# Layer 2's down stages as seven block products, in an attention and two-layer kernel

**Profiler page.** How to read it: one execution, slowest core, us unless ns; L and a number is a source line. 1 busy time by engine, 2 the same in 40 slices (tenths; PEclk the granted TensorE clock), 3 DMA queues, 4 the chain that set the end, 5 groups by cost and what they waited for, 6 DMA issues and landing times.

```text
span 862.7 us, 16138 instructions
## 1 busy us (share of the span) xinstructions
PE 848.2 (98%) x6052; PEld 833.4 (97%) x6052; DVE 592.0 (69%) x731; ACT 477.1 (55%) x1002; POOL 467.1 (54%) x471
## 2 busy tenths in 40 slices
PE   7899999999999999999999999999999999999998
PEld 4788999999999999999999999999999999999998
DVE  4768766479567568655557777778677777577982
ACT  5887666544565635555544455464455554555451
POOL 3766498673688674388866368222187202386100
PEclk9999999999999999999999999999999999999999
DMA  8862222322222332222222222266622275423587
GB/s 283 283 215 81 68 74 61 88 62 73 64 73 73 57 97 62 73 74 74 74 62 61 74 68 74 69 176 213 225 75 74 78 217 189 158 74 98 182 257 244
DMA packets 109868, 100.93 MB, mean 117 GB/s; under 512 B 8544, under 2 KB 87520, under 8 KB 109792
## 3 DMA queue, kind: packets, MB, share of 16 engines
q1 hardware_dynamic: 92544, 84.04, 32.8%
q10 hardware_dynamic: 17248, 15.87, 5.5%
HBM read 80.48 MB, written 19.40 MB: 116 GB/s over the span
## 4 chain that ended last, share of the span: by engine, by line
PE 92%; ACT 4%; DVE 3%; issue 1%; POOL 1%; DVEq 0%; POOLq 0%; ACTq 0%
PE banks L859 30%; PE banks L860 30%; PE banks L861 30%; ACT probs L1187 3%; PE banks L825 1%; DVE probsT L1525 1%; PE banks L753 0%; PE banks L758 0%; DVE acts L1465 0%; DVE xc_lo L1656 0%; PE banks L843 0%; DVE h L1633 0%; ACT acts L1105 0%; DVE neg_max L1512 0%; DVE banks L1505 0%
## 5 line engine op out<-in xcount | busy, mean ns | idle before, releaser
L859 PE MATMUL banks<-xc_hi,w_hi 128*128 128x384 f32 x844 | 282.6, 335 | 0.9 <-DVE xc_lo L1497 0.9
L861 PE MATMUL banks<-xc_hi,w_lo 128*128 128x384 f32 x844 | 282.0, 334 | 0.0
L860 PE MATMUL banks<-xc_lo,w_hi 128*128 128x384 f32 x844 | 281.9, 334 | 0.0
L859 PE MATMUL banks<-hs_hi,d_hi 128*128 128x384 f32 x544 | 182.0, 335 | 0.0
L860 PE MATMUL banks<-hs_lo,d_hi 128*128 128x384 f32 x544 | 181.7, 334 | 0.0
L861 PE MATMUL banks<-hs_hi,d_lo 128*128 128x384 f32 x544 | 181.7, 334 | 0.0
L859 PEld LDWEIGHTS banks<-xc_hi,w_hi 128*128 128x128 f32 x844 | 158.4, 188 | 1.4 <-DVE xc_lo L1497 1.1
L860 PEld LDWEIGHTS banks<-xc_lo,w_hi 128*128 128x128 f32 x844 | 158.4, 188 | 0.0
L861 PEld LDWEIGHTS banks<-xc_hi,w_lo 128*128 128x128 f32 x844 | 158.4, 188 | 0.0
L1435 DVE TENSOR_TENSOR w_lo<-w_raw,w_hi 128x1024 fp32r<-128x1024 f32 x58 | 75.5, 1303 | 81.2 <-ACT w_hi L1105 81.0
L580 POOL TENSOR_TENSOR w_raw<-w_raw 128x256 f32<-128x256 f32 x58 | 62.8, 1083 | 121.8 <-DVE d_lo L1611 52.2
(11 more groups left out here) (117 smaller groups left out, 1325.2 us busy)
## 6 DMA issues: line engine op xcount, KB each, us to landing
w_kept<-stash SPq DMA_DIRECT2D x56, 256.0 KB, 3.1
w_raw<-in_w_gate SPq DMA_DIRECT2D x36, 256.0 KB, 2.9
w_raw<-in_w_val SPq DMA_DIRECT2D x72, 128.0 KB, 2.9
d_raw<-in_w_out SPq DMA_DIRECT2D x36, 256.0 KB, 2.7
d_raw<-in_w_down SPq DMA_DIRECT2D x32, 256.0 KB, 2.9
v_sb<-in_v_rows SPq DMA_DIRECT2D x16, 384.0 KB, 4.8
w_raw<-in_w_in SPq DMA_DIRECT2D x24, 256.0 KB, 2.8
w_raw<-in_w_in SPq DMA_DIRECT2D x48, 128.0 KB, 2.8
```

The source lines that it names most:

```text
L859: pe.matmul(ps, w_h, v_h, start=first, stop=False, skip_group_check=joined)
L860: pe.matmul(ps, w_h, v_l, start=False, stop=False, skip_group_check=joined)
L861: return pe.matmul(ps, w_l, v_h, start=False, stop=last, skip_group_check=joined)
```

**Timings so far.**

| | before |
|---|---|
| time, median of three runs | 863.74 us (862.42 to 864.6) |
| span of the profiled execution | 862.7 us |
| TensorE busy | 848.2 us, 98% of the span, 6052 matmuls |
| VectorE busy | 592.0 us, 69% |
| ScalarE busy | 477.1 us, 55% |
| GpSimd busy | 467.1 us, 54% |
| chain that ended last, share of TensorE | 92% |
| data moved by DMA | 100.93 MB |

**Task.**

```python
def _moe_ref(x, w_gate, w_val, w_out, rms_g) -> np.ndarray:      # layer 1, d_ff 1536
    rms = np.sqrt(np.mean(x * x, axis=-1, keepdims=True) + 1e-06)
    xn = x / rms * rms_g
    g = xn @ w_gate
    silu = g * (1.0 / (1.0 + np.exp(-g)))
    val = xn @ w_val
    return (silu * val @ w_out).astype(np.float32)

def _moe2_ref(x, w_in, w_out) -> np.ndarray:                      # layer 2, d_ff 2048
    h = x @ w_in
    r = np.maximum(h, 0.0)
    g = r * r
    return (g @ w_out).astype(np.float32)
```

**Patch.** The down stages of r = 3 and r = 4 are now made of seven products too, by the code that the last run's used, made general over r. The 8 pairs of down weights are loaded, summed (GpSimd), rounded (ScalarE), subtracted (VectorE) and stored to the stash in the up stages of r = 1, 2 and 3, at steps 1, 4, 7; 1, 4, 7; and 1, 4. The seven products' weights are streamed from the stash in all three down stages. The operands lie in a ring of 6 pairs of chunks (duos) in the last run as before, of 4 in the two others, in places that hold layer 1's chunks and a weight buffer. In layer 2 the squares of the even chunks go from GpSimd to ScalarE. The sums T1 to T4 of runs 4 and 5 are made in the up stage before, in the activations' space that the run no longer needs; the order of the hidden blocks' sums is T3, T2, T1, T4, and some are made in the up stage. GpSimd makes the up weights' first sums right after the up stage in layer 2. The core of the diff:

```diff
 LAST = RUNS - 1
 PARTS = C2 // 2
-KEEPING = (LAST - 2, LAST - 1)
-KEPT_AT = (1, 3, 4, 6)
 K_A11, K_A12, K_A22, K_S1, K_S2, K_S3, K_S4 = range(7)
 D_ORDER = ("P1", "P7", "P6", "P2", "P5", "P4", "P3")
 D_WEIGHT = {"P1": K_A11, "P7": K_S3, "P6": K_S2, "P2": K_A12, "P5": K_S1, "P4": K_A22, "P3": K_S4}
-D_BLOCK = {"P1": (0, 0), "P7": (0, 1), "P6": (0, 1), "P2": (1, 0), "P5": (0, 0), "P4": (1, 0), "P3": (1, 1)}
+D_BLOCK = {"P1": (0, 0), "P7": (0, 1), "P6": (0, 0), "P2": (1, 0), "P5": (0, 1), "P4": (1, 0), "P3": (1, 1)}
 W_RING = 6
 HALF_T = NT // 2
-H_RING = 6
 DUOS = PARTS // 2
-def chunk_of(r, f):
-    return f ^ 2 if r == LAST - 1 else f
-def kept(r, f):
-    if r not in KEEPING or f < 0 or f // 2 not in KEPT_AT:
-        return None
-    return len(KEPT_AT) * KEEPING.index(r) + KEPT_AT.index(f // 2)
+E_ALL = 7 * DUOS
+N_ALL = 7 * PARTS
+COUNTED = N_ALL - 2
+def ring(r):
+    return 6 if r == LAST else 4
+KEEP_AT = {1: (1, 4, 7), 2: (1, 4, 7), 3: (1, 4)}
+KEEP0 = {r: sum(len(KEEP_AT[n]) for n in KEEP_AT if n < r) for r in (*KEEP_AT, PAIRS + 1)}
+Q_A21, Q_A11, Q_A12, Q_A22, Q_S1, Q_S2, Q_S3, Q_S4 = range(8)
+def stage_of(u):
+    return max(n for n in range(RUNS) if U0[n] <= u)
+def sum_count(u):
+    return max(u + 1 - PLAIN, 0)
...
+        def duo(r, low, e):
+            n = e % ring(r)
+            if r == LAST:
+                t = xc_lo if low else xc_hi
+            elif n < 2:
+                return two((hs_lo if low else hs_hi)[n][:])
+            else:
+                t, n = (w_lo if low else w_hi)[1], n - 2
             return two(t[:, n * PW:(n + 1) * PW])
-        def result(row, c):
-            return half_cols(LAST, row, c)
...
+            def load_part(r, n):
+                k = KEEP0[r] + n
+                if n == 0:
+                    sp.wait_ge(acc_done, 8 * r)
+                else:
+                    sp.wait_ge(keep_lo, 2 * k)
+                rows = w_down[2 * k * P:(2 * k + 1) * P, :]
+                sp.dma_start(stage(Q_A11), rows[:, 0:HALF_K]).then_inc(keep_in, 16)
+                sp.dma_start(stage(Q_A21), rows[:, HALF_K:D]).then_inc(keep_in, 16)
+                sp.dma_start(stage(Q_A12, 2), w_down[(2 * k + 1) * P:(2 * k + 2) * P, :]).then_inc(keep_in, 16)
+            def load_kept(r, n):
+                product_, j = divmod(n, PARTS)
+                g = N_ALL * turn(r) + n
+                if n == 0:
+                    all_kept(sp)
+                    sp.wait_ge(rows_done, 2 * turn(r))
+                if n >= W_RING:
+                    sp.wait_ge(part_done, parts_done(r, n - W_RING + 1))
+                sp.dma_start(w_kept[:, g % W_RING, :].bitcast(F32),
+                             stash[bass.ds((D_WEIGHT[D_ORDER[product_]] * PARTS + j) * P, P), :]).then_inc(kept_in[g % W_RING], 16)
+            def store_result(r, row, c):
+                to = tok(r) + c * NT
+                sp.dma_start(outT[row * P:(row + 1) * P, to:to + NT], result(r, row, c)).then_inc(stored, 16)
...
+            def part_sums(k):
+                pool.wait_ge(keep_in, 48 * (k + 1))
+                nc.gpsimd.tensor_tensor(stage(Q_S1), stage(Q_A21), stage(Q_A22), ALU.add).then_inc(keep_add, 1)
+                nc.gpsimd.tensor_tensor(stage(Q_S3), stage(Q_A11), stage(Q_A21), ALU.subtract).then_inc(keep_add, 1)
+                pool.wait_ge(keep_add, 4 * k + 1)
+                nc.gpsimd.tensor_tensor(stage(Q_S2), stage(Q_S1), stage(Q_A11), ALU.subtract).then_inc(keep_add, 1)
+                pool.wait_ge(keep_add, 4 * k + 3)
+                nc.gpsimd.tensor_tensor(stage(Q_S4), stage(Q_A12), stage(Q_S2), ALU.subtract).then_inc(keep_add, 1)
...
-                n = u - U0[r]
-                if first_layer(r):
-                    pool.wait_ge(act_a_done, u + 1)
-                    pool.wait_ge(c21_done, steps_done(u))
-                    nc.gpsimd.tensor_tensor(h_half(n, 0), sa[:], va[:], ALU.mult).then_inc(ha_done, 1)
-                else:
-                    pool.wait_ge(act_a_done, u + 1)
-                    nc.gpsimd.tensor_tensor(h_half(2 * n, 0), sa[:], sa[:], ALU.mult).then_inc(ha_done, 1)
+                pool.wait_ge(act_a_done, u + 1)
+                pool.wait_ge(c21_done, steps_done(u))
+                nc.gpsimd.tensor_tensor(h_half(u - U0[r], 0), sa[:], va[:], ALU.mult).then_inc(ha_done, 1)
             def h_b(u, r):
-                n = u - U0[r]
-                if first_layer(r):
-                    pool.wait_ge(act_b_done, u + 1)
-                    pool.wait_ge(c22_done, steps_done(u))
-                    nc.gpsimd.tensor_tensor(h_half(n, 1), sbuf_b[:], vb[:], ALU.mult).then_inc(hb_done, 1)
-                else:
-                    pool.wait_ge(act_b_done, u + 1)
-                    nc.gpsimd.tensor_tensor(h_half(2 * n, 1), sbuf_b[:], sbuf_b[:], ALU.mult).then_inc(hb_done, 1)
+                pool.wait_ge(act_b_done, u + 1)
+                pool.wait_ge(c22_done, steps_done(u))
+                nc.gpsimd.tensor_tensor(h_half(u - U0[r], 1), sbuf_b[:], vb[:], ALU.mult).then_inc(hb_done, 1)
...
+                    if u > S0[r] and first_layer(r):
                         h_a(u - 1, r)
                     if u + 2 < U0[q]:
                         weight_sum(u + 2, 0)
                     if u == U0[q] - 1 and first_layer(r):
                         down_low(M0[r])
-                    if u > S0[r]:
+                    if u > S0[r] and first_layer(r):
                         h_b(u - 1, r)
                     if u + 2 < U0[q]:
                         for i in (1, 2, 3):
                             weight_sum(u + 2, i)
+                    if r in KEEP_AT and s in KEEP_AT[r]:
+                        part_sums(KEEP0[r] + KEEP_AT[r].index(s))
                 if r == LAST:
                     break
-                sums_at = (3, 4, 9, 10) if r in KEEPING else (1, 2, 3, 4)
+                if not first_layer(r):
+                    for u in (U0[q], U0[q] + 1):
+                        for i in range(4):
+                            weight_sum(u, i)
+                    continue
                 for m in range(M0[r], M0[q]):
                     f = m - M0[r]
-                    if m + 1 < M0[q] and first_layer(r):
+                    if m + 1 < M0[q]:
                         down_low(m + 1)
                     if f == 0:
                         h_a(U0[q] - 1, r)
                         h_b(U0[q] - 1, r)
-                    if f in sums_at:
-                        n = sums_at.index(f)
-                        if r in KEEPING:
-                            pool.wait_ge(dlo_done, m + 1)
+                    if f in (1, 2, 3, 4):
                         for i in (0, 1):
-                            weight_sum(U0[q] + n // 2, 2 * (n % 2) + i)
-            h_a(U0[RUNS] - 1, LAST)
-            h_b(U0[RUNS] - 1, LAST)
+                            weight_sum(U0[q] + (f - 1) // 2, 2 * ((f - 1) % 2) + i)
...
+            def strassen_down(r):
+                d, end = turn(r), U0[r + 1]
+                for n, product_ in enumerate(D_ORDER):
+                    banks = {"P2": z_banks, "P7": y_banks, "P4": y_banks}.get(product_, x_banks)(r)
+                    fresh = product_ in ("P1", "P7", "P2")
+                    if product_ == "P1":
+                        pe.wait_ge(c11_done, steps_done(end - 1))
+                        pe.wait_ge(c21_done, steps_done(end - 1))
+                    if product_ == "P6":
+                        pe.wait_ge(p1_out, 2 * d + 2)
+                    if product_ == "P5":
+                        pe.wait_ge(p6_out, 2 * d + 2)
+                    if product_ == "P4":
+                        pe.wait_ge(p7_kept, 2 * d + 2)
+                    if product_ == "P3":
+                        pe.wait_ge(r22_done, 2 * d + 2)
+                    for i in range(DUOS):
+                        e = n * DUOS + i
+                        pe.wait_ge(duo_lo, lows(r, e))
+                        if e < E_ALL - 1:
+                            for j in range(2):
+                                for row in range(2):
+                                    mm = part(r, e, j, row, banks, fresh)
+                                mm.then_inc(part_done, 1)
+                        else:
+                            for row in range(2):
+                                for j in range(2):
+                                    mm = part(r, e, j, row, banks, fresh)
+                                mm.then_inc(rows_done, 1)
+                        if e == 0:
+                            p3(end - 1, r)
...
+            def part_high(r, k, n):
+                if n == 0:
+                    act.wait_ge(acc_done, 8 * r)
+                    act.wait_ge(keep_out, 16 * k)
+                act.wait_ge(keep_add, 4 * k + (1, 4)[n])
+                to, of = ((0, 4), (4, 7))[n]
+                copy(stage_out[:, to:of, 0, :], stage(Q_A11 + to, of - to).rearrange("p (n c) -> p n c", c=HALF_K), keep_hi)
+            def part_store(k):
```

(251 more changed lines are left out.)

499 lines of the change are left out of this document (149 added, 350 removed).

**After the run.** The kernel now needs 2.9% more time.

| | before | after |
|---|---|---|
| time, median | 864.17 us (862.42 to 866.11) | 889.4 us (886.54 to 890.6) |
| ratio, 95% interval | | 1.0287 (1.0269 to 1.0305) |
| profiled execution: its time, span | -, 862.7 us | 888.98 us, 887.2 us |
| TensorE busy, matmuls | 848.2 us, 6052 | 848.6 us, 5956 |
| granted clock, mean | 1.000 | 0.983 |

The times are medians of four runs each, one more than the three of the table before. The 96 matmuls are gone, and the kernel is 25 us slower. The down stages are what was forecast: this is the busy time by stretch in the kernel after, for a stretch of the new down stage of r = 3, one of r = 4 and the end of the last one (compare).

A forecast was written before the change was run, and what follows sets the result against it. The prediction took TensorE to bound the kernel: 96 matmuls fewer at 172 ns take off 16.5 us, giving 847.2 us, and about 3 us of new waits make 850 us, 80% between 846.5 and 857.

The forecast's parts named there:

- 96 matmuls fewer: Down stages of r = 3 and 4: 336 matmuls each in place of 384, at 172 ns, 16.5 us less, giving 847.2 us.
- 0.5 to 1.5 us of waiting in each new down stage: TensorE's waits claimed per new seven-product stage, with operands four duos ahead and VectorE's work crowded at duos 20 to 24.
- about 51 us of VectorE's work: Each new down stage: low parts, block sums, splits and additions on VectorE, claimed to fit in a stage of 57.9 us.
- GpSimd's four more sums per part: Up stages: 3.2 us more every third step, above GpSimd's 0.6 us slack per step; 1 us of waits allowed over these stages.
- strongest way to end slower: GpSimd's backlog and VectorE's near-full stages stall TensorE 0.3 us in 34 steps and 56 new duos: 27 us, about 874 us.

**Why the prediction was wrong.**

The main cause: the change made the up stages of r = 1 to 3 40.8 us longer (105.4, 101.2 and 65.1 us against 87.4, 86.3 and 57.2), because the eight parts of down weights are summed, rounded and split there. GpSimd, which makes the sums, was already busy for 6.2 to 7.1 us of each 7.2 to 7.4 us step in the middle of such a stage, and it made a part's four sums (3.1 us) last in the step, so that ScalarE, in order, stood still for them and TensorE for ScalarE. With GpSimd's four sums first in the step in place of last the kernel took 868.3 us, not 889.4: half of the loss of 41.7 us (889.4 against 847.7, the time before less 16.5 us for 96 matmuls) was order. With the sums left out it took 854.6 us: another 13.7 us was GpSimd's work for them. The last 6.9 us is what the remaining work costs, 5.4 us of it in the three up stages.

Point by point:

- The prediction held that TensorE bounds the kernel and that 96 matmuls fewer are worth 16.5 us. Right. The two down stages went from 67.6 us each to 59.4 and 60.4, 15.4 us less together.
- It allowed 0.5 to 1.5 us of waiting in each new down stage, with about 51 us of VectorE's work and the weights streamed. Right in size, if anything too much: at the old stage's own pace (67.6 us for 384 matmuls and the 6 of the product that is put off from the last up step, 173 ns each) 342 take 59.3 us, so 59.4 and 60.4 us hold 0.1 and 1.1 us of waiting. VectorE's 48.2 us of work in each of the two and 257 to 260 GB/s did no harm.
- It saw that GpSimd's four more sums per part, 3.2 us, are more than its slack, and that late sums hold ScalarE and then TensorE, and it put 1 us on that over all these stages. This is the step that failed. The chain was named, and its price was not worked out. It has three engines in a row. GpSimd ends its step's own work late and makes the sums behind it. ScalarE comes to the rounding of the first part 4.1 us before the first sum is there, and can't pass it. c_t, ScalarE's copy that TensorE needs for its fourth product of the step, stands behind it. In place of 1 us TensorE waited 24.1 us for c_t, about 3 us in each of eight places. The order of the three engines in one step, written down with the times of the rows, could have shown that such a wait comes with every part.
- The prediction's sum left out ScalarE's two roundings (1.9 us a part) and VectorE's two low parts (25.4 us in all, 3.2 us a part) in the up stages altogether; only the down stages' VectorE load was added up. The low parts were a term put at nothing without a reason: without them, and with the sums first, the kernel took 859.7 us against 868.3.
- Its strongest way to end slower was 874 us, by 0.3 us of stall in every step and every duo (pair of chunks) of the new down stages. The culprit, GpSimd's backlog, was part of the answer, the form was not: about 1.2 us of waiting in the two new down stages together, and 18.0, 14.9 and 7.9 us in three up stages (which have 32 steps, not the 34 it counted).

Several of my own forecasts after the result fell too. With the rounding moved one step later the kernel took 877.9 us and not 847 to 852: ScalarE's wait for the sums went (40.1 to 2.0 us), but that gave only 11.5 us, since VectorE then waited 33 us for GpSimd, and a load of weights held back by the same edit made TensorE wait 5.1 us in place of 1.2. With the sums moved to VectorE as well it took 881.1 us, where 852 to 862 was forecast on the view that GpSimd's load was all that was left. And the lower clock, which by the records' mean of 0.983 looked worth 15 us, cost nothing: with 110 matmuls that nothing reads put into TensorE's waits the clock was 1.000 and the time 889.1 us. The Trainium skill, page "TensorE: Matmul & The Clock Gate", section "HAM oscillation — how this bites in real kernels", counts the slow phases after a stall as extra wall time; this kernel's trace shows the slow phases, and the run with these matmuls shows no extra time. In it TensorE waited 8.9 us for VectorE after the waits for c_t, where the kernel after had no such wait.

What stays open: how the last 20 us with the sums first divide into queueing on GpSimd, queueing on VectorE and the slowing of each by the other. Leaving out either load took part of it (13.7 and 8.6 us), and moving the sums from one to the other, with the rounding a step later, gave nothing (881.1 against 877.9 us). Versions with a part's sums and low parts spread over several steps were not tried.

**What to carry to other kernels.**

Where TensorE has no slack, price the helper work of every engine at the step where it stands, not the stage's average: write the order of each in-order engine for one step, and ask what stands behind each new wait. Put a producer's new work ahead of what its consumer will block on, or let the consumer come to it a step later; but see first whether the engine behind them has room. And before crediting a lower clock with lost time, ask whether the matmuls at full speed would have had their operands.

**What the runs showed of the hardware that was not expected.**

- VectorE's additions with two operands in SBUF slow down beside GpSimd's work: in the kernel after, the low part of 128 x 768 takes 0.95 us with GpSimd idle (the down stages), and 1.4 to 2.05 us in 21 of the 31 cases that lie inside GpSimd's busy time. With the sums on VectorE, the 128 x 256 sum takes 0.41 to 1.24 us. GpSimd is slowed as well: with the sums first in the step, beside more of VectorE's work, its 128 x 256 sums of down weights took 732 to 1746 ns, and 32 of them 34.9 us in place of 24.5. Additions that read one operand from PSUM (128 x 384) kept to 0.51 to 0.56 us, with GpSimd busy or idle. The tile view of the low parts of the down weights in the kernel after, both shapes in one line (shortest/median/longest ns; the mean is 1618 ns for 128 x 1024 and 1553 ns for 128 x 768):

```profile
L1684 DVE TENSOR_TENSOR stage_out<-stage_raw,stage_out x16: 946/1754/1760, 235.3 to 570.5; 128x1024 fp32r<-128x1024 f32 x8, 128x768 fp32r<-128x768 f32 x8
```

The Trainium skill, page "GPSIMD Engine Reference", section "Specifications", has the two engines share their SBUF interfaces, with contention for VectorE's instructions that have two SBUF inputs. The traces agree.
- Idle times of TensorE of much the same length went with different clocks: in the kernel after, an idle time of 1.8 us ended at 234.9 us, and the granted clock was 0.69 over 234 to 238 us; the run without VectorE's low parts had an idle time of 1.9 us that ended at 307.8 us, and its clock stayed at 1.00 in the 13 us that followed. Why the two differ is not shown.
